# Attention with two MLPs: transposed probabilities copied out of PSUM a whole tile at a time, alternately by ScalarE and VectorE

### What does this kernel compute?

```python
mask = q_assign[:, :, :, None] == k_assign[:, :, None, :]
scores = scale * np.matmul(q, k.transpose(0, 1, 3, 2))
scores = np.where(mask, scores, -1000000000.0)
scores = scores - np.max(scores, axis=-1, keepdims=True)
attn = np.exp(scores)
attn = attn / (np.sum(attn, axis=-1, keepdims=True) + 1e-09)
return np.matmul(attn, v).astype(np.float32)
...
x = np.ascontiguousarray(attn_out.transpose(0, 2, 1, 3)).reshape(B * S, H * D)
x = _moe_ref(x=x, **moe_kwargs)
return _moe2_ref(x=x, **moe2_kwargs)
```

### Which lines change?

Before, each tile's two PSUM banks were copied by two engines, 128 x 384 each, with a pair of semaphores for each bank. After, one engine copies both banks of a tile in one instruction of 128 x 768: ScalarE the odd tiles (the block's first, 2i-3), VectorE the even ones (2i-2). ScalarE's copy stands ahead of the block's exponentials, where its first copy stood between them and its second behind them; VectorE's copy stands at the block's end, and the one in the middle is gone. The six transposes signal once, after the last, and the transposes of a tile wait ahead of the first for the whole copy of the tile before.

```diff
--- before.py
+++ after.py
@@ -160,8 +160,9 @@
         guard_done = sem("guard_done")
         inv_done = sem("inv_done")
         normed = sem("normed")
-        turned = [sem("turned0"), sem("turned1")]
-        turn_copied = [sem("turn_copied0"), sem("turn_copied1")]
+        turned = sem("turned")
+        odd_copied = sem("odd_copied")
+        even_copied = sem("even_copied")
         pv_done = sem("pv_done")
         ctx_hi = sem("ctx_hi")
         ctx_lo = sem("ctx_lo")
@@ -190,6 +191,11 @@
         y_ready = sem("y_ready")
         y_hi = sem("y_hi")
         y_drained = sem("y_drained")
+
+        def whole_rows(h, m):
+
+            to = probsT[:, h, :, m * P:(m + 1) * P].rearrange("p (i j) q -> p i j q", i=2)
+            return to, bank_t[:, :, 0:HALF].rearrange("p i (j q) -> p i j q", q=P)
 
         def x_col(g, half):
 
@@ -492,21 +498,19 @@
             def exps(g, t):
                 act.wait_ge(max_done, TILES * g + t + 1)
                 if not isinstance(g, int) or g > 0 or t >= 4:
-                    act.wait_ge(turned[1], TILES * g + t - 3)
+                    act.wait_ge(turned, TILES * g + t - 3)
                 act.activation(probs[:, t % 4].rearrange("p (i n) -> p i n", i=2),
                                bank_s[:, 2 * (t % 2):2 * (t % 2) + 2, 0:HALF], ACT.Exp,
                                bias=neg_max[:, t % 4:t % 4 + 1],
                                accum_out=row_sum[:, t % 4:t % 4 + 1]).then_inc(exp_done, 1)
 
-            def copy_turned(g, t):
-
-                act.wait_ge(turned[0], TILES * g + t + 1)
-                h, m = t // QT % 2, t % QT
+            def copy_odd(g, t):
+
+                act.wait_ge(turned, TILES * g + t + 1)
                 if not isinstance(g, int) or 2 * g + t // QT >= 2:
                     act.wait_ge(pv_done, 2 * g + t // QT - 1)
-                act.activation(probsT[:, h, 0:QT // 2, m * P:(m + 1) * P],
-                               bank_t[:, 0, 0:HALF].rearrange("p (j q) -> p j q", q=P),
-                               ACT.Copy).then_inc(turn_copied[0], 1)
+                to, turned_probs = whole_rows(t // QT % 2, t % QT)
+                act.activation(to, turned_probs, ACT.Copy).then_inc(odd_copied, 1)
 
             def context_hi(g, h, half):
                 act.wait_ge(pv_done, 2 * g + h + 1)
@@ -515,10 +519,10 @@
                                ACT.Copy).then_inc(ctx_hi, 1)
 
             def att_block(g, i, first=False, ahead=True):
-                one, two = 2 * i - LAG, 2 * i - LAG + 1
+                one = 2 * i - LAG
+                if not (first and one < 0):
+                    copy_odd(g, one)
                 exps(g, 2 * i)
-                if not (first and one < 0):
-                    copy_turned(g, one)
                 if ahead and i == 0:
                     copy_scores(g + 1)
                 exps(g, 2 * i + 1)
@@ -535,8 +539,6 @@
                     context_hi(g - 1, 1, 1)
                 if i == 5:
                     high_piece(2 * g + 1, 1, g + 1)
-                if not (first and two < 0):
-                    copy_turned(g, two)
                 if ahead and i == 3:
                     mask_rows(g + 1, 1)
                 if not first and i == 1:
@@ -560,8 +562,8 @@
                     att_block(g, i)
             for i in range(BLOCKS):
                 att_block(PAIRS - 1, i, ahead=False)
-            for t in range(LAG):
-                copy_turned(PAIRS, t - LAG)
+            copy_odd(PAIRS, -3)
+            copy_odd(PAIRS, -1)
             for h in range(2):
                 for half in range(2):
                     context_hi(PAIRS - 1, h, half)
@@ -733,13 +735,13 @@
                 both = slice(2 * i % 4, 2 * i % 4 + 2)
                 dve.reciprocal(row_inv[:, both], row_sum_g[:, both]).then_inc(inv_done, 1)
 
-            def copy_turned(g, t):
-                dve.wait_ge(turned[1], TILES * g + t + 1)
-                h, m = t // QT % 2, t % QT
+            def copy_even(g, t):
+
+                dve.wait_ge(turned, TILES * g + t + 1)
                 if not isinstance(g, int) or 2 * g + t // QT >= 2:
                     dve.wait_ge(pv_done, 2 * g + t // QT - 1)
-                dve.tensor_copy(probsT[:, h, QT // 2:QT, m * P:(m + 1) * P],
-                                bank_t[:, 1, 0:HALF].rearrange("p (j q) -> p j q", q=P)).then_inc(turn_copied[1], 1)
+                to, turned_probs = whole_rows(t // QT % 2, t % QT)
+                dve.tensor_copy(to, turned_probs).then_inc(even_copied, 1)
 
             def context_lo(g, h, half):
                 to, at = out_row(h, 0), out_row(h, half)
@@ -749,14 +751,12 @@
                                   x_hi[to:to + D, cols].bitcast(F32), ALU.subtract).then_inc(ctx_lo, 1)
 
             def att_block(g, i, first=False, ahead=True):
-                one, two = 2 * i - LAG, 2 * i - LAG + 1
+                two = 2 * i - LAG + 1
                 row_max(g, 2 * i)
                 if not (first and i == 0):
                     guard(g, i - 1)
                     inverse(g, i - 1)
                 row_max(g, 2 * i + 1)
-                if not (first and one < 0):
-                    copy_turned(g, one)
                 if ahead and i == 0:
                     find_cluster(g + 1, 0)
                 if ahead and i == 1:
@@ -772,7 +772,7 @@
                     low_q(g + 1, 0)
                     low_q(g + 1, 1)
                 if not (first and two < 0):
-                    copy_turned(g, two)
+                    copy_even(g, two)
 
             low_q(0, 0)
             low_q(0, 1)
@@ -787,8 +787,7 @@
                 att_block(PAIRS - 1, i, ahead=False)
             guard(PAIRS, -1)
             inverse(PAIRS, -1)
-            for t in range(LAG):
-                copy_turned(PAIRS, t - LAG)
+            copy_even(PAIRS, -2)
             for h in range(2):
                 for half in range(2):
                     context_lo(PAIRS - 1, h, half)
@@ -963,19 +962,22 @@
             def turn(g, t):
 
                 pe.wait_ge(normed, TILES * g + t + 1)
+                if t % 2 == 0:
+                    if not isinstance(g, int) or TILES * g + t > 0:
+                        pe.wait_ge(odd_copied, TILES // 2 * g + t // 2)
+                else:
+                    pe.wait_ge(even_copied, TILES // 2 * g + (t + 1) // 2)
                 for i in range(2):
-                    if not isinstance(g, int) or TILES * g + t > 0:
-                        pe.wait_ge(turn_copied[i], TILES * g + t)
                     for j in range(3):
                         k = (3 * i + j) * P
                         last = pe.transpose(bank_t[:, i, j * P:(j + 1) * P], probs[:, t % 4, k:k + P], ident[:])
-                    last.then_inc(turned[i], 1)
+                last.then_inc(turned, 1)
 
             def values(g, h, part, ahead):
 
                 if part == 0:
-                    for i in range(2):
-                        pe.wait_ge(turn_copied[i], TILES * g + QT * h + QT)
+                    for done in (odd_copied, even_copied):
+                        pe.wait_ge(done, TILES // 2 * g + QT // 2 * (h + 1))
                     pe.wait_ge(v_loaded[h], 16 * (g + 1))
                     if not isinstance(g, int) or g > 0:
                         pe.wait_ge(ctx_lo, 4 * g + 2 * h + 2)
```

### What does the profiler show before the change?

How to read it: one execution, slowest core, us unless ns; L and a number is a source line. 1 busy time by engine, 2 the same in 40 slices (tenths; PEclk the granted TensorE clock), 3 DMA queues, 4 the chain that set the end, 5 groups by cost and what they waited for, 6 DMA issues and landing times.

```text
span 795.8 us, 13559 instructions
## 1 busy us (share of the span) xinstructions
PE 767.2 (96%) x4337; PEld 672.2 (84%) x4337; DVE 512.0 (64%) x959; ACT 490.9 (62%) x973; POOL 328.8 (41%) x352
## 2 busy tenths in 40 slices
PE   3899999999999999999999999989999999999997
PEld 1676766677676999999999999989998998999896
DVE  3878988988975753433433464566667667667665
ACT  2677777877774433433433343357877777777874
POOL 2455555554644950000000146654444454454443
PEclk9999999999999999999999999999999999999999
DMA  7567456656612410000000033310001001001001
GB/s 184 132 166 176 118 145 175 156 117 165 135 52 67 119 55 1 2 0 1 0 0 0 13 112 126 107 40 2 1 1 41 0 1 40 0 0 40 0 0 40
DMA packets 24466, 50.26 MB, mean 63 GB/s; under 512 B 3953, under 2 KB 6001, under 8 KB 24433
## 3 DMA queue, kind: packets, MB, share of 16 engines
q1 hardware_dynamic: 24400, 49.81, 23.7%
q10 hardware_dynamic: 32, 0.05, 0.0%
HBM read 26.25 MB, written 3.15 MB: 37 GB/s over the span
## 4 chain that ended last, share of the span: by engine, by line
PE 74%; DVE 12%; issue 5%; ACT 4%; POOL 3%; DVEq 1%; DMA 1%; POOLq 0%; ACTq 0%
PE bank_s L1092 28%; PE bank_t L1049 14%; PE bank_o L1049 14%; PE bank_t L971 5%; PE bank_s L947 5%; PE bank_o L989 5%; POOL el_q L422 2%; DVE neg_max L721 2%; DVE probsT L741 2%; ACT el_r L633 1%; DVE el_q L872 1%; DVE el_p L875 1%; ACT el_r L635 1%; DVE el_q L879 1%; PE bank_o L923 1%
## 5 line engine op out<-in xcount | busy, mean ns | idle before, releaser
L353 POOL TENSOR_SCALAR probs<-probs,row_inv 128x768 f32<-128x768 f32 x96 | 86.0, 909 | 108.6 <-DVE row_inv L734 108.6
L496 ACT ACTIVATE probs<-bank_s,neg_max 128x768 f32<-128x768 f32 x96 | 86.6, 902 | 54.7 <-DVE neg_max L721 54.7
L422 POOL TENSOR_TENSOR el_q<-el_a,el_v 128x384 f32<-128x384 f32 x64 | 65.2, 1018 | 129.3 <-DVE el_q L879 92.1
L400 POOL TENSOR_TENSOR win_lo<-stage,win_hi 128x512 fp32r<-128x512 f32 x16 | 21.3, 1331 | 191.6 <-DVE win_hi L829 191.6
L721 DVE TENSOR_REDUCE neg_max<-bank_s 128x1 f32<-128x768 f32 x96 | 91.5, 953 | 11.5 <-PE bank_s L947 9.3
L971 PEld LDWEIGHTS bank_t<-ident,probs 128*128 128x128 f32 x576 | 65.2, 141 | 34.3 <-POOL probs L353 24.6
L971 PE MATMUL bank_t<-ident,probs 128*128 128x128 f32 x576 | 82.8, 278 | 7.7 <-ACT probsT L507 4.0
L947 PE MATMUL bank_s<-k_op,q_op 80*128 80x384 f32 (+1 forms) x384 | 83.8, 362 | 3.2 <-DMA k_op<-clT 2.6
L1049 PE MATMUL bank_o<-x_hi,win_lo 128*128 (+1 forms) x256 | 86.1, 336 | 0.0
L1049 PE MATMUL bank_t<-x_hi,win_lo 128*128 (+1 forms) x256 | 86.1, 336 | 0.0
L1092 PE MATMUL bank_s<-g_hi,wout_hi 128*128 128x384 f32 x256 | 86.0, 336 | 0.0
(11 more groups left out here) (110 smaller groups left out, 1693.1 us busy)
## 6 DMA issues: line engine op xcount, KB each, us to landing
stage<-in_w SPq DMA_DIRECT2D x32, 256.0 KB, 2.8
stage<-in_m SPq DMA_DIRECT2D x32, 256.0 KB, 2.7
k_op<-k_hi SPq DMA_DIRECT2D x32, 192.0 KB, 3.2
q_op<-q_hi SPq DMA_DIRECT2D x16, 384.0 KB, 4.7
raw_q<-in_qT SPq DMA_DIRECT2D x8, 384.0 KB, 3.2
raw_k<-in_kT SPq DMA_DIRECT2D x8, 384.0 KB, 3.8
k_op<-k_lo SPq DMA_DIRECT2D x16, 192.0 KB, 4.9
q_op<-q_lo SPq DMA_DIRECT2D x16, 192.0 KB, 4.9
```

Source lines behind the costliest of these rows:

```text
L353: pool.tensor_scalar(probs[:, t % 4], probs[:, t % 4], row_inv[:, t % 4:t % 4 + 1], 1.0, ALU.mult, ALU.mult).then_inc(normed, 1)
L400: pool.tensor_tensor(lo[:, cols], stage[:, slot], hi[:, cols].bitcast(F32), ALU.subtract).then_inc(ready, 1)
L422: pool.tensor_tensor(el_q[:, f % 4], el_a[:, f % 2], el_v[:, f % 2], ALU.mult).then_inc(r_den, 1)
L496: act.activation(probs[:, t % 4].rearrange("p (i n) -> p i n", i=2), bank_s[:, 2 * (t % 2):2 * (t % 2) + 2, 0:HALF], ACT.Exp, bias=neg_max ...
```

### How fast was the old version?

| | |
|---|---|
| time, median of 3 runs | 797.83 us (796.75 to 798.7) |
| time of the profiled execution | 797.6 us |
| span of the profiled execution, first to last instruction | 795.8 us |
| granted TensorE clock, mean | 1.000 |
| busy over the span: PE, DVE, ACT, POOL | 96%, 64%, 62%, 41% |
| busy from 100 to 150 us (in the attention): PE, DVE, ACT, POOL | 49.26, 44.14, 38.33, 27.93 us |

### Faster or slower?

The kernel needs nearly the same time, 0.38% more.

| | before | after |
|---|---|---|
| time, median | 797.69 us (796.75 to 798.75, 12 runs) | 800.52 us (799.04 to 802.85, 12 runs) |
| ratio of the times | | 1.0038, 95% interval 1.0027 to 1.0048 |
| the profiled execution's own time | 797.6 us | 799.04 us |
| its span | 795.8 us | 797.0 us |
| busy from 100 to 150 us: PE, DVE, ACT, POOL | 49.26, 44.14, 38.33, 27.93 us | 49.14, 42.92, 37.80, 29.33 us |

The change makes the kernel slower by 0.4%, 2.8 us. VectorE and ScalarE have less to do (DVE 512.0 us busy before, 505.3 after; ACT 490.9 and 486.9), and the time rises all the same. GpSimd alone has more to do: its scaling of a tile took 0.98 us in the mean where it took 0.91, 92.9 us in all for 86.0.

A forecast was written before the change was run, and what follows sets the result against it. TensorE was taken as nearly full (49.26 of 50 us busy), so better copies could give back at most about 3 us. The terms +2 - 1.1 + 0.4 made about +1 us: 798.8 us, between 796 and 804.

The forecast's parts named there:

- -1.1 for the waits: In the attention, TensorE's waits for ScalarE's copy out of bank_t (1.1 us) were to mostly go.
- +0.4 for longer copies at the end: At the attention's tail, longer copies were to add under 1 us, entered in the sum as +0.4.
- The term for the loaded blocks (+2 us): Where VectorE has cluster and low-part work, six transposes end about 0.14 us later, once or twice per pair: 1 to 2 us.
- Both still come in time: In the block read, both exponentials end later but still before TensorE's next scores need them, by 0.1 to 0.3 us.
- The engine times: ScalarE: two half copies at 0.37 become one at 0.77 us; VectorE drops about 0.47 and lengthens its last copy by 0.40.
- such savings bring nothing while TensorE is busy: Where the change acts, TensorE is nearly full; ScalarE's and VectorE's time falls a little, but neither sets the pace on average.
- The fear that exponentials miss the scores in each block: Slow side: exponentials miss the scores by 0.15 us in each of 48 blocks, giving 805 us; no chance stated.

### Why was the prediction right on the side and the range, and wrong in its parts?

The forecast was 798.8 us, in 796 to 804, slower a little likelier than faster. The time was 800.52, ratio 1.0038 (1.0027 to 1.0048): within the range and on the side held likely, but nearly three times the forecast loss (2.8 us for 1.0).

**The main cause.** The change saves VectorE and ScalarE work that TensorE never waited for, and makes the single copies longer (0.96 us for 0.55 on VectorE, 0.81 for 0.48 on ScalarE). With TensorE reaching its faster rate at nearly the same time, the attention ended 2.37 us later than before, and the longer copies cost in three places.

- In the last three tiles, 1.24 us. A tile copied whole by one engine holds bank_t, the one PSUM buffer of the transposed tile, longer against the next tile's transposes, and lets none of them begin on a first half that is already free. TensorE's two waits there grew from 0.71 and 0.34 us to 1.14 each.
- In the first pair of heads, whose blocks have no product with v yet, 0.75 us. ScalarE's whole-tile copy stands ahead of its two exponentials, and by the timeline TensorE's next scores wait for the second of them.
- In the five regular pairs behind it, 0.43 us. The same queue of ScalarE brings its copy of the next pair's cluster scores 0.1 us too late in each.

With these three places mended and every other tile still copied whole, the attention ended 0.48 us later than before, not 2.37, and the kernel took 798.76 us (ratio 1.0013 to the kernel before) where the changed kernel took 800.48.

**The step that failed most: where the copies are waited for.** The prediction read TensorE's waits for copies from 50 to 250 us, 2.5 us in total, and expected the 1.1 us for ScalarE's copy mostly to go. Those 1.1 us were two waits in the last tiles (0.71 and 0.34 us), where nothing could hide a copy, and there they grew to 2.28 us. The two terms for this, -1.1 for the waits and +0.4 for longer copies at the end, make -0.7 us; they measured +1.24. With only the last three tiles copied by halves again, the stretch from the tile ahead of them to the last one's transposes fell from 6.26 to 5.45 us (5.02 before).

**A term that was left out: the first pair.** The stretch read began at 50 us, behind the first pair. In it the changed kernel lost 0.75 us, though TensorE's waits for copies in its blocks did not grow (2.90 us before, 2.64 after). The whole-tile copy (0.71 us to ScalarE's next start), two exponentials (0.88 us to the next start and 0.99 to the sum's end) and TensorE's second scores and transposes follow one another. The pair's third, fourth and fifth blocks (two tiles each) took 4.30, 4.30 and 4.43 us, where before they took 3.58, 4.07 and 4.50. With the kernel before and ScalarE's half copy (0.49 us) alone moved ahead of the exponentials, these blocks took 12.08 us (12.15 before, 13.03 changed): the place alone does not make the loss. The kernel before with one wait for both halves, the copies left as they were, lost 0.37 us in the first pair and 0.44 in the last tiles. With the first pair's odd tiles alone copied by halves again, ScalarE's half ahead of the exponentials, the three blocks still took 12.75 us. With halves for all of the pair's tiles up to there, and in their old places, they took 12.16.

**The term for the loaded blocks (+2 us) was wrong.** It said that all six transposes wait where VectorE is late and end 0.14 us later, once or twice in each pair. In the block that it read they did end about 0.35 us later, and one block earlier TensorE waited 0.27 to 0.30 us for VectorE's copy in each pair, but the pair made it up before its end. With the joined wait alone, put into the kernel before, TensorE's waits for VectorE's copy grew to 3.9 us from 50 to 240 us, and the time of a pair stayed at 28.38 us. A wait of TensorE inside a period is no loss unless the period's end moves.

**The exponentials.** "Both still come in time" nearly held in the regular pairs: the scores waited 0.2 us for an exponential once in a pair, and the pair made it up. In the first pair they waited in each of the three blocks that lost time, and there they stand in the chain that fills the block. In a regular pair's first block ScalarE also copies the cluster scores between the exponentials; that copy ended 0.05 us before TensorE began on it, and TensorE came 0.1 us late. With that one copy moved ahead of the exponential the pair fell from 28.46 to 28.36 us. The prediction looked only at the exponentials' consumer in one regular block and not at the other work in that queue.

**What was luck.** The terms add up to 1.3 us, which the prediction rounds to 1. In them +2 us stands for a loss that was not there, -0.7 for one of +1.24, and nothing for the first pair's 0.75 and the cluster scores' 0.43. The right side and a time within the range came from errors that in part cancelled.

**What held.** The engine times: 0.71 us to ScalarE's next start (0.77 estimated) and 0.41 us more for VectorE's last copy (0.40). That such savings bring nothing while TensorE is busy 49.14 of 50 us held too: VectorE's 6.7 us and ScalarE's 4.0 us of saved work show nowhere in the time. The fear that exponentials miss the scores in each block, for 805 us, did not come true. With ScalarE's whole-tile copy behind its first exponential, where its copy had stood before, the kernel did take 805.06 us, but by TensorE's waits for that copy: 28 of them from 50 to 240 us, 7.9 us in all, of which a pair kept 0.37.

**What stays open.** The profiled execution of the changed kernel in which these marks were read took 2.9 us more than that of the kernel before. Of these, 2.37 us are found in the attention, 0.33 lie in the MLPs, whose program the change does not touch (543.75 us before; 544.08 and 544.18 in the changed kernel's two profiles; 543.65 to 544.66 in the others), and the rest outside the span. No run ties the MLPs' part to the change. The first pair's 0.75 us compares one execution with one: in another profile, of a kernel with the same program up to the last three tiles, the first pair took 29.19 us, 1.32 more than before. How its loss divides between ScalarE's longer copy, VectorE's and the joined wait is not shown, nor why the pairs got 0.10 us shorter when a half copy alone was moved ahead.

### What carries over to other kernels?

A buffer with one copy in PSUM is held from the first write to the end of the last read. Halves drained by two engines in parallel (0.48 and 0.55 us here) give it back sooner than a whole drained by one (0.81 or 0.96), even where the whole saves both engines time. Whether that matters is read at the start and at the end of a pipeline, where little other work hides it, and not in its middle alone, so the trace is to be read from the first microsecond to the last block. When an instruction is moved or made longer in an engine's queue, list every consumer behind it, the side work too, and ask whether each period's end moves.

### What did the runs show of the hardware?

TensorE's rate at the start is not fixed by the program. Eight score matmuls took 2.91 to 2.92 us at 22 us in nine of the ten profiles, and 1.65 to 1.77 us only from about 32 us on. In the fastest execution of the changed kernel they took 1.66 us from 22 us on. That was worth 1.7 us in the first pair (26.88 us against 28.62 for the same program). The granted clock read 1.00 (the 2.4 GHz level) from 20 to 30 us in both. The kernel before, then that execution:

```profile
22.49 2.91 PE L947 MATMUL bank_s<-k_op,q_op 128*128 128x384 f32 x8
```

```profile
22.30 1.66 PE L946 MATMUL bank_s<-k_op,q_op 128*128 128x384 f32 x8
```

In the run with the drain and the first pair's odd tiles by halves TensorE fell back: eight score matmuls took 1.67 us at 36.58 us and again 2.91 us at 41.54, after it had stood idle for 0.41 and 1.20 us in between. Here the granted clock shows it: 1.00 from 40 to 41 us, 0.50 (the 1.2 GHz level) from 42 to 44, 1.00 again from 45. The run that differed from it only by a ScalarE copy ahead of an exponential in each pair's first block had nearly the same two waits, 0.44 and 1.20 us, and did not fall back (1.65 us at 41.95). The same three blocks took 13.89 us in the one and 12.75 in the other.

The Trainium skill's page "TensorE: Matmul & The Clock Gate" (Part 1) says that the engine starts cold at 1.2 GHz, runs at 2.4 GHz after sustained work and can fall back after idle time. The fall in that run, to a granted clock of 0.50, agrees. At the start the durations agree in kind (2.91 to 1.67 us is a ratio of 1.74), and the recorded granted clock of 1.00 does not.

In the MLPs TensorE has one wait of 2.6 us, at 527 to 537 us, in all ten profiles. Around it the granted clock stayed at 1.00 in six of them; in the other four it read 0.83 to 0.89 over 525 to 535 us. The MLPs took 543.65 to 544.18 us in the six and 544.32 to 544.66 in the four. A comparison of two profiles' spans can be off by up to 1.0 us from the MLPs alone; the marks in the attention agreed from pair to pair within 0.04 us.
